# Attention scores from three f32r products, with a new order of the work and matmuls ahead of the front

**Profiler page.** One profiled execution on the slowest core, in us unless ns is written; L12 is line 12 of the kernel. 1 busy time (PEld: TensorE's weight loads), 2 busy tenths in 40 slices (PEclk: granted clock), 3 DMA queues, 4 the chain that ended last, 5 costly groups with the idle time before them and its releaser, 6 DMA issues.

```text
span 586.8 us, 16146 instructions
## 1 busy us (share of the span) xinstructions
PE 559.9 (95%) x6746; PEld 471.6 (80%) x6746; DVE 359.3 (61%) x914; ACT 232.2 (40%) x517; POOL 227.2 (39%) x340
## 2 busy tenths in 40 slices
PE   0799899999999999999999999999999999999997
PEld 0356689999967789999977789999977789999675
DVE  7469778576577356676577356576577353225771
ACT  2634337112456345212365345212366342113562
POOL 6113513433378222324278222234278311212781
PEclk9999989999999999999999999999999999999999
DMA  8646523132200012232110012130000010000001
GB/s 267 215 116 175 145 77 80 51 89 75 56 33 2 35 35 51 60 83 60 43 61 2 23 46 51 50 92 3 2 1 1 24 45 1 1 2 1 1 1 68
DMA packets 39303, 32.63 MB, mean 56 GB/s; under 512 B 28800, under 2 KB 35584, under 8 KB 39104
## 3 DMA queue, kind: packets, MB, share of 16 engines
q1 hardware_dynamic: 36720, 24.71, 15.5%
q10 hardware_dynamic: 2512, 6.89, 3.4%
HBM read 27.07 MB, written 4.52 MB: 54 GB/s over the span
## 4 chain that ended last, share of the span: by engine, by line
PE 84%; DVE 4%; issue 4%; ACT 3%; DMA 2%; POOL 2%; SPq 1%; POOLq 0%; DVEq 0%
PE tb L947 37%; PE sA L947 25%; PE ob L947 8%; PE sB L947 6%; PE tb L1130 6%; ACT RU L695 1%; DVE nmax L880 1%; PE tb L1046 1%; DMA KVN<-in_kvN 1%; POOL Y L520 1%; DMA rows_scratch<-RU 1%; POOL AR L515 0%; ACT stage L685 0%; PE sA L1046 0%; DVE AR L906 0%
## 5 line engine op out<-in xcount | busy, mean ns | idle before, releaser
L947 PE MATMUL tb<-w_hi,VK 128*128 128x384 f32 x216 | 59.1, 342 | 0.5 <-DVE VK L777 0.5
L947 PE MATMUL sA<-w_hi,VK 128*128 128x384 f32 x168 | 47.3, 344 | 0.0
L535 POOL TENSOR_TENSOR rstd<-ve,mhalf 128x1 f32<-128x1 f32 x24 | 13.8, 574 | 83.1 <-DVE ve L840 83.0
L947 PEld LDWEIGHTS tb<-w_hi,VK 128*128 128x128 f32 x216 | 39.5, 188 | 1.2 <-ACT RU L664 0.7
L542 POOL TENSOR_TENSOR GQ<-RU,GQ 128x384 fp32r<-128x384 f32 x16 | 16.1, 1016 | 58.9 <-ACT GQ L668 58.9
L509 POOL TENSOR_TENSOR KVN<-KVN,ecol 128x320 f32<-128x320 f32 x24 | 18.7, 783 | 51.4 <-DMA KVN<-in_kvN 44.9
L831 DVE BATCH_NORM_STATS2 bst<-pt 128x6 f32<-128x512 f32 x24 | 16.6, 692 | 32.7 <-ACT pt L642 32.7
L947 PE MATMUL tb<-w_lo,VK 128*128 128x384 f32 x108 | 36.4, 337 | 0.0
L553 POOL TENSOR_TENSOR rr<-rr,mone 128x2 f32<-128x2 f32 x48 | 34.1, 711 | 4.0
L551 POOL TENSOR_SCALAR rr<-rs 128x2 f32<-128x2 f32 x48 | 10.7, 223 | 64.3 <-DVE wins L818 44.9
L515 POOL TENSOR_TENSOR AR<-AR,rden 128x320 f32<-128x320 f32 x24 | 18.9, 786 | 37.7 <-DVE rden L759 37.7
(11 more groups left out here) (229 smaller groups left out, 1610.2 us busy)
## 6 DMA issues: line engine op xcount, KB each, us to landing
qkT<-in_qkT SPq DMA_DIRECT2D x48, 160.0 KB
KVN<-in_kvN SPq DMA_DIRECT2D x24, 320.0 KB, 4.4
stage<-in_weights ACTq DMA_DIRECT2D x10, 384.0 KB, 4.8
out<-outb SPq DMA_DIRECT2D x24, 160.0 KB, 1.8
Y<-in_oN SPq DMA_DIRECT2D x3, 960.0 KB, 5.1
late<-in_wcat ACTq DMA_DIRECT2D x1, 1158.0 KB, 12.4
Y<-in_oN ACTq DMA_DIRECT2D x1, 960.0 KB, 10.2
OT<-in_wout_t ACTq DMA_DIRECT2D x1, 768.0 KB, 13.7
```

Source lines behind the costliest of these rows:

```text
L535: pool.tensor_tensor(rstd[:, t:t + 1], ve[:, t:t + 1], mhalf[:, :], ALU.pow).then_inc(rstd_ready, 1)
L947: return nc.tensor.matmul(out, lhsT, rhs, start=start, stop=stop, **kw)
```

**Old kernel.**

- median of 3 runs: 589.79 us (584.79 to 591.42)
- profiled execution: 588.64 us, span 586.8 us
- TensorE busy: 559.9 us (95%)
- TensorE weight loads: 471.6 us (80%)
- VectorE busy: 359.3 us (61%)
- ScalarE busy: 232.2 us (40%)
- GpSimd busy: 227.2 us (39%)
- chain that ended last: PE 84%, DVE 4%, issue 4%, ACT 3%, DMA 2%, POOL 2%
- TensorE idle before its first instruction: 16.3 us

**Computes.**

```python
for t in range(S):
    m_new = np.maximum(f_gate[:, :, t] + m, i_gate[:, :, t])
    f_stab = np.exp(f_gate[:, :, t] + m - m_new)
    i_stab = np.exp(i_gate[:, :, t] - m_new)
    C = f_stab * C + i_stab * einsum('bhd,bhe->bhde', vt, kt)
    n = f_stab * n + i_stab * kt
    y[:, :, t] = sigmoid(o_gate) * (C @ qt) / np.maximum(np.abs(n . qt), 1.0)
```

```python
logits = x @ w_gate                      # the best 2 of 4 experts, softmax of the two
q, k, v = x @ wq[e], x @ wk[e], x @ wv[e]
scores = np.where(causal, -1e9, scale * (q @ k.transpose(0, 2, 1)))
a = softmax(scores); ye = a @ v @ wo[e]
out += mask * w * ye
```

**Change tried.** The scores' operands q and k are kept as f32r tiles (ScalarE copies both), VectorE writes what the rounding leaves of each (the rests) into free places of other tiles, and every score is the sum of three f32r products: q by k, the rest of q by k, q by the rest of k. The third is cut at 384 columns, where the halves of the rest of k lie apart; the mask stays with VectorE. The gate columns of vc go to a tile of their own. Both halves of the recurrence's values lie in one PSUM tile, so that they are added in two operations and not four. 48 matmuls that nothing reads stand before the first transposes of the front, and one GpSimd copy waits for the third part. Both lists of words have a new order (the first line of each is shown).

```diff
-RAMP = """kw0 c0.0.0 c0.0.1 c0.0.2 c0.1.0 c0.1.1 D0 c0.1.2 c1.0.0 S0 w3 cl0.0 c1.0.1 cl0.1 D1 O0 kw1 c1.0.2 c1.1.0 kw2 c1.1.1 S1
...
-BATCH = """v3 kw0+ kw1+ u1 v4 v5 u2 u3 D0+ vend u4 u5 sig+ S0+ sp0.0 sp0.1 O0+ D1+ sp1.0 sp1.1 gated0 S1+ sp2.0 sp2.1 D2+ O1+
...
+RAMP = """c0.0.0 c0.0.1 kw0 c0.0.2 c0.1.0 c0.1.1 c0.1.2 D0 cl0.0 S0 c1.0.0 c1.0.1 kw1 w3 O0 D1 c1.0.2 S1 cl0.1 c1.1.0 c1.1.1 w4
...
+BATCH = """kw0+ v3 u1 v4 v5 D0+ u2 u3 vend u4 S0+ u5 sig+ sp0.0 kw1+ sp0.1 sp1.0 O0+ D1+ sp1.1 kw2+ sp2.0 gated0 sp2.1 gated1
...
 KV, KG = 2, 12
+WARM = 48
...
-        qS = late[:, 0:2 * S].rearrange("p (e n) -> p e n", e=2)
-        kS = late[:, 2 * S:4 * S].rearrange("p (e n) -> p e n", e=2)
-        vg = late[:, 2 * NC * DU - NC * (EV + E):2 * NC * DU].rearrange("p (t n) -> p t n", t=NC)
+        VKf = VK[:, :, :].rearrange("p a n -> p (a n)")
+        qS, kS = [VKf[:, j * 2 * S:(j + 1) * 2 * S].rearrange("p (e n) -> p e n", e=2) for j in range(2)]
+        rest0 = VKf[:, 4 * S:6 * S].rearrange("p (j n) -> p j n", j=2)
+        rest = sb("rest", [P, HF], f32r)
+        vg = late[:, 6 * S:6 * S + NC * EV].rearrange("p (t n) -> p t n", t=NC)
         low = late[:, 2 * NC * DU:]
...
         AB = RU[0:2 * BH, 0:S]
         parts = RU[0:2 * BH, S:S + 3 * S // 2].bitcast(bf16).rearrange("p (a n) -> p a n", a=3)
         ones = RU[P - BH:P, 0:3 * S // 2].bitcast(bf16).rearrange("p (a n) -> p a n", a=3)
+        with nc.sbuf_tensor("rest_q", [P, HF], f32r) as rest_q:
+            pass
         outb = sb("outb", [P, 2, DM])
...
         den, rden = sb("den", [P, H]), sb("rden", [P, 2, H])
         lx, wins = sb("lx", [P, NC, E]), sb("wins", [P, NC, E])
-        lg = vg[:, :, EV:EV + E]
+        lg = sb("lg", [P, NC, E])
         lm, ls = sb("lm", [P, NC]), sb("ls", [P, NC])
...
-        psPV = [x.rearrange("p (h n) -> p h n", h=HH) for x in (obank[:, 0:HC], psI[:, 1, 2 * HC:3 * HC])]
+        psPV = psI[:, :, 2 * HC:3 * HC].rearrange("p k (h n) -> p k h n", h=HH)
 
         gate_ld, bias_ld, wo_ld = sem("gate_ld"), sem("bias_ld"), sem("wo_ld")
...
             return src.rearrange("p (e n) -> p e n", e=2), pt[i][:, :, s0 * P:s1 * P]
 
+        def rest_of(j, p, hf):
+
+            if p == 0:
+                return rest0[:, j, hf * HF:hf * HF + HF]
+            if hf:
+                return GQ[:, (6 + j) * HF:(7 + j) * HF]
+            return rest[:, :] if j else rest_q[:, :]
...
             pool.wait_ge(gstack, 1)
-            pool.wait_ge(gsum, 2)
+            pool.wait_ge(gparts, 3)
             pool.tensor_copy(t1[0:BH, :], AB[BH:2 * BH, :]).then_inc(gcopy, 1)
...
                     t = at[0]
                     act.wait_ge(ring_full, ring_at("vc", b, t))
-                    act.activation(vg[:, t, :], ring_bank("vc", b, t)[:, 0:EV + E], ACT.Copy).then_inc(vc_ready, 1)
-                if name == "q":
+                    act.activation(lg[:, t, :], ring_bank("vc", b, t)[:, EV:EV + E], ACT.Copy).then_inc(lg_ready, 1)
+                    act.activation(vg[:, t, :], ring_bank("vc", b, t)[:, 0:EV], ACT.Copy).then_inc(vc_ready, 1)
+                if name in ("q", "k"):
                     hf, p = at
-                    act.wait_ge(ring_full, ring_at("q", b, hf, p))
-                    act.activation(qS[:, p, hf * HF:hf * HF + HF], ring_bank("q", b, hf, p)[:, 0:HF], ACT.Copy,
-                                   scale=QSCALE).then_inc(q_ready, 1)
+                    act.wait_ge(ring_full, ring_at(name, b, hf, p))
+                    dst = (qS if name == "q" else kS)[:, p, hf * HF:hf * HF + HF]
+                    act.activation(dst, ring_bank(name, b, hf, p)[:, 0:HF], ACT.Copy,
+                                   scale=QSCALE if name == "q" else 1.0).then_inc(q_hi if name == "q" else k_hi, 1)
                 if name == "gates":
                     act.wait_ge(lx_ready, b + 1)
...
                 dve.wait_ge(t_in, m + 1)
                 for u in range(2):
-                    for g in range(2):
-                        part = Tr[CS * u:CS * u + CS, HH * g:HH * g + HH, :]
-                        V.tensor_tensor(part, part, psPV[u ^ g][CS * u:CS * u + CS], ALU.add).then_inc(o_read, 1)
-                dve.wait_ge(o_read, 4 * m + 4)
+                    part = Tr[CS * u:CS * u + CS].rearrange("p (g h) n -> p g h n", g=2)
+                    V.tensor_tensor(part, part, psPV[CS * u:CS * u + CS, ::1 - 2 * u], ALU.add).then_inc(o_read, 1)
+                dve.wait_ge(o_read, 2 * m + 2)
                 yc = Chain(dve, ychain, KAY * (NC * b + c), KAY)
                 yc.step(V.tensor_scalar(den[:, :], Tr[:, :, D], -1.0, 1.0, ALU.mult, ALU.max))
...
                 ch = Chain(dve, lchain, KG * b, KG)
-                dve.wait_ge(vc_ready, NC * b + NC)
+                dve.wait_ge(lg_ready, NC * b + NC)
                 dve.wait_ge(exp_table, 1)
...
                         dve.wait_ge(biased, NX * b + x + 1)
                         V.tensor_tensor(ur[:, x % 6, :], ur[:, x % 6, :], bk, ALU.mult).then_inc(g_ready, 1)
+                    if name == "q":
+                        hf, p = at
+                        dve.wait_ge(q_hi, QN[b, hf, p])
+                        if (hf, p) == (0, 1):
+                            for r in range(2):
+                                wait(dve, out_st[r], 16 * b * NC // 2)
+                        V.scalar_tensor_tensor(rest_of(0, p, hf), ring_bank("q", b, hf, p)[:, 0:HF], QSCALE,
+                                               qS[:, p, hf * HF:hf * HF + HF].bitcast(f32), ALU.mult, ALU.subtract).then_inc(q_ready, 1)
                     if name == "k":
                         hf, p = at
-                        dve.wait_ge(ring_full, ring_at("k", b, hf, p))
-                        V.tensor_copy(kS[:, p, hf * HF:hf * HF + HF], ring_bank("k", b, hf, p)[:, 0:HF]).then_inc(k_ready, 1)
+                        dve.wait_ge(k_hi, QN[b, hf, p])
+                        V.tensor_tensor(rest_of(1, p, hf), ring_bank("k", b, hf, p)[:, 0:HF],
+                                        kS[:, p, hf * HF:hf * HF + HF].bitcast(f32), ALU.subtract).then_inc(k_ready, 1)
                     if name == "gates":
                         gates(b)
...
 
                 r = c % 2
                 pe.wait_ge(p_ready, m + 1)
-                if m == 0:
-                    pe.wait_ge(c_lo, 1)
-                wait(pe, o_read, 4 * m)
+                wait(pe, o_read, 2 * m)
                 pe.wait_ge(mst_ready, (NC + 1) * b + c + 2)
                 for h, u, g in tiles4():
                     keys, n = half(u ^ g), HH * g + h
-                    mm(psPV[u ^ g][half(u), h, :], W[keys, r, n * CS:n * CS + CS], vN[keys, r, n, :])
+                    mm(psPV[half(u), u ^ g, h, :], W[keys, r, n * CS:n * CS + CS], vN[keys, r, n, :])
                 for h, u, g in tiles4():
                     rows = slice(HD * g, HD * g + D)
...
                 pe.wait_ge(k_ready, QN[b, hf, p])
                 if x == 0:
-                    wait(pe, o_read, 4 * NC * min(B, b + 2))
+                    wait(pe, o_read, 2 * NC * min(B, b + 2))
                 if FREED[x]:
                     pe.wait_ge(p_exp, 2 * NU * b + FREED[x])
                 if 2 in BANKS[x]:
                     take("score", b, x)
-                def part(e, c0, c1):
-                    return mm(scores_of(x, e)[:, c0:c1], qS[HD * e:HD * e + HD, p, i * P:i * P + P],
-                              kS[HD * e:HD * e + HD, p, c0:c1])
+                own = slice(i * P, i * P + P)
+                rest_q = rest_of(0, p, hf)[:, i * P - hf * HF:i * P - hf * HF + P]
+
+                def part(c0, c1):
+
+                    for n in range(3):
+                        for e in c0:
+                            rows = slice(HD * e, HD * e + HD)
+                            q_ = rest_q[rows, :] if n == 1 else qS[rows, p, own]
+                            for h in range(2 if n == 2 else 1):
+                                lo, hi = (max(c0[e], h * HF), min(c1[e], h * HF + HF)) if n == 2 else (c0[e], c1[e])
+                                if lo < hi:
+                                    k_ = rest_of(1, p, h)[rows, lo - h * HF:hi - h * HF] if n == 2 else kS[rows, p, lo:hi]
+                                    y = mm(scores_of(x, e)[:, lo:hi], q_, k_, start=(n == 0), stop=(n == 2 and hi == c1[e]))
+                    return y
 
                 if w <= 512:
-                    part(0, 0, w)
-                    y = part(1, 0, w)
+                    y = part({0: 0, 1: 0}, {0: w, 1: w})
                 else:
-                    part(1, 0, w - 512).then_inc(side_done, 1)
-                    part(0, 0, 512)
-                    part(1, w - 512, w)
+                    part({1: 0}, {1: w - 512}).then_inc(side_done, 1)
+                    part({0: 0, 1: w - 512}, {0: 512, 1: w})
                     pe.wait_ge(side_done, SIDE[b, x])
-                    y = part(0, 512, w)
+                    y = part({0: 512}, {0: w})
                 y.then_inc(sc_full, 1)
...
 
```

(29 more changed lines are left out.)

**After the run.** New time over old: 0.9943, so faster.

The changed kernel takes 583.1 us (median of 20 runs, 579.82 to 589.34), the kernel before 585.57 us (median of 20, 582.88 to 591.42). The ratio is 0.9943, with a 95% interval of 0.9918 to 0.9969: 0.57% faster, about 3.3 us. The ratio leaves out two slow runs of the changed kernel (589.22 and 589.34 us), so that it is not the quotient of the medians, which lie 2.5 us apart; over all runs the means differ by 0.5%, 2.9 us. The profiled execution of the changed kernel took 581.51 us; that of the kernel before, 588.64 us, lies 3 us above the median of its runs, so that the two traces show a larger difference (7.2 us of span) than the kernels have.

A forecast was written before the change was run, and what follows sets the result against it. TensorE, busy 95% of the span, was taken to bound the kernel nearly everywhere. From 590 us, 9 us for the scores and 2 us for the front were subtracted, giving 579 us, range 567 to 593.

The forecast's parts named there:

- 9 us from the scores: Score products on TensorE: three f32r passes save 14 us of 48.0 over four batches; 9 us stay after deductions.
- 2 us from the front: First composing products: clock already up saves some 4 us; GpSimd's later copy delays the transposes, so 2 us are left.
- the pace of f32: Score products: old f32 pair of 640-column rows costs 0.98 ns a column, three f32r passes 0.68, 30% less.
- The base: Old score products' cost, from which the saving was taken: 27.3 + 20.7 = 48.0 us over four batches.
- The deductions: Scores: side pieces running alone, more instructions and 128-column pieces take a third of the 14 us; 9 us stay.
- f32r heads would not overlap: Rival, scores: passes cost 1.37 ns a column, not 0.98; 19 us more, near 607 us; slower by over 1%: 0.14.
- 128-column pieces in f32r run at the pace of whole f32 products: Second rival, scores: about 3 us a batch lost, 12 in all; time near 590 us; no chance of its own given.
- VectorE's new work would hide: VectorE (61% busy): the rests of q and k should hide behind TensorE; no time was given for them.

**Why the prediction was right in direction and range, and too large in size.**

The forecast was 579 us, 2% faster: 9 us from the scores and 2 us from the front, with a chance of 0.60 for a gain of over 1%. Measured was a ratio of 0.9943 (medians 583.1 against 585.57 us), a gain within 1%, which had a chance of 0.26. That 579 lies so near to 583.1 is partly luck: the sum started from 590, a median of three runs, where the median of twenty is 585.57, and from there the same deductions give 574.6 us.

**Main cause.** The kernel is faster because TensorE, which is busy 96% of the span, gets through a batch's score rows in 10.28 us and not in 10.87, 2.4 us over four batches (43.5 to 41.1). With f32 scores put back into the changed kernel the ratio to the kernel before went from 0.9943 to 1.0025 (0.9990 to 1.0060), and three batches took 1.8 us more. Not all of what the rows save arrives: against those f32 scores the rows of three batches take 3.0 us less, and 0.8 of the missing 1.2 us are TensorE standing (2.4 us in these batches, 1.6 with f32); the rest is not explained. What is left of the measured 3.3 us, about 0.9, lies within the intervals: everything in the change but the score products gave, with f32 scores, no time that can be told from zero (0.1% faster to 0.6% slower).

**The mis-sized step: the pace of f32.** The direction and the mechanism were right, the size of the scores' term was not. The forecast took 0.98 ns a column for the old products from a row of 640 keys, and 0.68 ns for three f32r passes in pairs. The second number holds: a row grows by 0.17 to 0.18 us for each 128 keys more (0.55, 0.72, 0.90 us at 256, 384, 512), which is 0.68 ns for each of the 256 columns of a pair. The first doesn't: with f32 a row grows by 0.21 us (0.42, 0.64, 0.85, 1.06, 1.28, 1.49 us at 128 to 768), 0.83 ns a column, also at 640 and 768 keys, where pieces run alone. The 1.25 us that were divided are the row's busy length: 1.07 us by this slope, 0.11 us of a fixed part, and 0.07 us by which the duration of the last product runs past the start of the next, at 293.10 us. A row that stands alone has about 0.2 us of the fixed part, with f32 and with f32r. So the pace gains 18% and not 30%: 0.038 us on each of 42 blocks of 128 keys in a batch, 1.6 us, or 6.4 us over four batches where the forecast had 14, before any deduction. The base was too long as well: the busy times of the two groups of score products, which overlap with their neighbours, add up to 48.0 us, and the rows take 43.5 us from their starts.

The fixed part shows at the first pair of a row, which takes 0.34 us where the next equal pair takes 0.23 (and 0.22 against 0.12, 0.17 against 0.11), and behind the last one (0.21 against 0.12 in a row of 256 keys). The Trainium skill, TensorEngine Tiling (Array Packing), section Tiling Modes under its key properties, says that a change of tiling mode drains TensorE. The trace agrees in that half-height products behind full-height ones cost 0.06 to 0.11 us more at the first pair; that a drain is the cause is not shown.

**The deductions were too small.** A third was taken off for narrow pieces; measured, six tenths go, to narrow pieces and to the new order. A pair of 128 columns takes 0.11 us, hardly less than one of 256 (0.12), so that rows with many 128-column pieces gain little or nothing: 128 keys went from 0.42 to 0.48 us, 640 keys only from 1.28 to 1.24 or 1.26 us. (A row of 512 keys, which has one such pair, goes from 1.06 to 0.89.) In a row of 128 keys the weight loads of the three pairs start 0.11 us apart too (315.02, 315.13, 315.24 us), so they may set this floor; no run tests it. This leaves 1.0 us of 1.6 a batch (11.27 to 10.28). And the new order separates rows that stood next to each other in the old one and shared the fixed part (640 and 512 keys together 2.15 us before, 1.28 + 1.06 with f32 in the new order), which takes 0.4 us (10.87 to 11.27). 0.6 us a batch stay.

**The rivals.** That f32r heads would not overlap, for 607 us, is refuted: both heads of a pair start together, and a pair of 512 takes 0.23 us. That 128-column pieces in f32r run at the pace of whole f32 products, lose 3 us a batch and leave the time as it was, is not so as a mechanism: such a pass takes 0.11 us a pair, an f32 product of that width 0.21, and the loss is 0.6 us a batch. But the floor of 0.11 us eats over a third of the gain, and a gain of 0.57% is closer to this rival's none than to the forecast's 2%.

**The front.** The forecast left 2 us for a clock that the 48 early matmuls have brought up before the composing products start. It is not up there: behind the 48, TensorE stands 1.89 us and does six short transposes, still at the faster pace (0.58 us for the six, 0.87 without the 48), and then the granted clock is 0.50 from 19.3 to 22.3 us, while the first composing products run. With the 48 in the kernel before it is 0.50 there too. The first trace of the kernel before runs its first six composing matmuls in 5.78 us and its first product with X at 61.1 us, the changed kernel in 4.54 us and at 56.5 us, which looks like more than was forecast. Two further traces of the unchanged kernel before had 5.02 and 4.42 us, and X at 57.0 and 57.3 us: the moment at which the clock rises differs between executions. The 48 matmuls alone, added to the kernel before, gave a ratio of 1.0004 (0.9972 to 1.0036); taken out of the change, 0.998 (0.9942 to 1.0019). Their worth can't be told from zero: the first interval leaves room for 1.6 us, the second, against 0.9943 with them, for 4.9 us. The Trainium skill, TensorE: Matmul & The Clock Gate, section What's actually happening, says that the number of slow matmuls at the start varies from run to run of one kernel. The traces agree: the unchanged kernel reached X at 61.1, 57.0 and 57.3 us.

**The order of the words** was given nothing in the sum, and by itself it gains nothing: with f32 scores the changed kernel isn't faster than before. But it is a condition of the rest. With the old order the changed kernel took 598.8 us, a ratio of 1.0239: the rest of q stood behind VectorE's chain for the gates, TensorE waited 1.6 us in each batch, and in three of the four the granted clock fell to 0.50 behind the wait. The forecast said that VectorE's new work would hide because VectorE is busy 61% of the time; it does, where the order puts the rests in time.

Not tried: rows without 128-column pieces, the old order with only the gates moved behind the second half of q, and the shares of the two-operation value sums and of the later GpSimd copy alone.

**What to carry to other kernels.**

Take the pace of a product from how rows of different lengths differ, not from one row: the slope is what a faster pass changes, and the fixed part stays. When f32 is replaced by three f32r passes on half-height operands, expect about a fifth on long pieces and nothing on pieces of 128 columns, as measured here, and cut rows accordingly. Before a difference between two single traces is given to a change, profile the unchanged kernel again: here 4 of 4.6 us in the front vanished.

**What the runs showed of the hardware that was not expected.**

- A pair of half-height f32r matmuls takes 0.11 us at 128 columns, 0.12 at 256, 0.17 to 0.18 at 384 and 0.23 at 512: below 256 columns there is nothing to gain.
- After TensorE had stood for 1.57 us ahead of a score row, the granted clock was 0.84, then 0.50 (1.2 GHz) in the two 2-us windows from 292 us on. The same came behind the like waits of two other batches and not behind that of the last: a short wait can cost more than itself.
- The 48 early matmuls brought the clock up (six transposes behind them took 0.58 us, 0.87 without them), but the granted clock was 0.50 again from 19.3 to 22.3 us, so that the products they were meant for started at the 1.2 GHz level.
- In the front of the first trace of the kernel before, the six composing matmuls took 0.96 us each, later ones of the same width 0.56, and yet the view of windows gives a granted clock of 1.00 for 23 to 26 us: a slow clock at the start of a trace has to be read from the durations.
